# Gathering the last stage's first tiles after the blocks that hold their rows, and weighting them on VectorE

## What was changed

It touches four places.

In the beginning VectorE fills a new tile `nought` with zeros, in the row of memsets. SP stores it to the last three blocks of `y_dram` (three stores of 160 KB), after the last logits and ahead of the first expert's weights. ACT waits for these stores before its first relu.

After the routing, between `admit(0, 0)` and `copy_block(0, 0)`, VectorE computes in eight steps, for each tile, the number of the furthest block that holds one of the rows of this or an earlier tile, as two counts: of even and of odd blocks (`last_block`). To keep what these need, one routing step writes to a new tile (`upto`) and not in place. SP's load of expert 6 waits for `table_ready` 3 and not 2.

At the start of stage three POOL no longer waits for all stores. For each of the tiles 0, 1 and 2 (`LEAD = 3`) it reads the two counts into registers, waits until `y_out[0]` and `y_out[1]` have reached them, and does a small multiplication into `mark`; then the two gathers. Tile 3's gathers wait for all stores. The wait for `b_hidden` stays in front.

ACT's waits for all stores and its `first_part` of the tiles 0 to 2 go. VectorE does that weighting instead (`combine_alone`: wait for the gathers, multiply in place, then `combine`). On PE `keep_warm(36)` goes, and `turn_tile(0)` moves ahead of the wait for w_in.

```diff
+            sp.wait_ge(rows_set, 1)
+            for b in range(NBLK - UNREAD, NBLK):
+                sp.dma_start(y_dram[b * P:(b + 1) * P], nought[:]).then_inc(y_zeroed, 16)
+
             for e in range(E):
                 if e == E - LATE:
-                    sp.wait_ge(table_ready, 2)
+                    sp.wait_ge(table_ready, 3)
...
-            for u in range(2):
-                pool.wait_ge(y_out[u], 16 * ((NBLK + 1 - u) // 2) + 16)
             pool.wait_ge(b_hidden, 2 * NBLK + R)
+            pool.wait_ge(table_ready, 3)
+
+            def blocks_of(t):
+
+                even = pool.value_load(last_block[0:1, 0, t:t + 1], min_val=0, max_val=NBLK // 2)
+                odd = pool.value_load(last_block[0:1, 1, t:t + 1], min_val=0, max_val=NBLK // 2)
+                pool.wait_ge(y_out[0], even * 16 + 32)
+                pool.wait_ge(y_out[1], odd * 16 + 16)
+                step(pool.tensor_tensor(mark[:], half[:], half[:], ALU.mult))
 
             def gather_y(t):
+                if t < LEAD:
+                    blocks_of(t)
+                elif t == LEAD:
+                    for u in range(2):
+                        pool.wait_ge(y_out[u], 16 * ((NBLK + 1 - u) // 2) + 16)
                 pool.wait_ge(s_x2, done(t - R))
...
+            act.wait_ge(y_zeroed, 16 * UNREAD)
             relu(0, 0)
...
-            for u in range(2):
-                act.wait_ge(y_out[u], 16 * ((NBLK + 1 - u) // 2) + 16)
-            first_part(0, 0, 0)
-            first_part(1, 1, 0)
-            first_part(2, 0, 1)
             softmax(0, 0)
...
+            dve.memset(nought[:], 0.0).then_inc(rows_set, 1)
             dve.memset(state[:], 0.0).then_inc(rows_set, 1)
...
             admit(0, 0)
+            step(dve.tensor_scalar(reach_i[:], incl[:], float(P - 1), None, ALU.add))
+            step(dve.tensor_scalar(reach_i[:], reach_i[:], P.bit_length() - 1, None, ALU.logical_shift_right))
+            step(dve.tensor_copy(reach[:], reach_i[:]))
+            step(dve.tensor_tensor(reach[:], reach[:], nblk[:].unsqueeze(2).broadcast_to([P, E, NT]), ALU.add))
+            step(dve.tensor_reduce(furthest[:, 1], reach[:].rearrange("p e t -> p t e"), AX, ALU.max))
+            step(dve.tensor_scalar(furthest[:, 0], furthest[:, 1], -1.0, None, ALU.add))
+            step(dve.tensor_copy(furthest_i[:], furthest[:]))
+            dve.tensor_scalar(last_block[:], furthest_i[:], 1, None, ALU.logical_shift_right
+                              ).then_inc(table_ready, 1)
             copy_block(0, 0)
...
+            def combine_alone(t, u, turn):
+
+                dve.wait_ge(s_gathered[u], 32 * turn + 32)
+                step(dve.tensor_scalar(yab[:, u, 0], yab[:, u, 0], top_w[:, 0, t:t + 1], None, ALU.mult))
+                combine(t, u)
...
-            combine(0, 0)
+            combine_alone(0, 0, 0)
             copy_xT(0, s_turned, s_xT)
 
             dve.wait_ge(wout_in, 16)
             dve.tensor_tensor(wout_sb[:], wout_sb[:], g_sb[:].unsqueeze(2).broadcast_to([P, FT, DM]),
                               ALU.mult).then_inc(wout_scaled, 1)
-            combine(1, 1)
+            combine_alone(1, 1, 0)
             copy_xT(1, s_turned, s_xT)
-            combine(2, 0)
+            combine_alone(2, 0, 1)
...
+            turn_tile(0)
             pe.wait_ge(win_in, 48)
-            keep_warm(36)
-            turn_tile(0)
             in_layer(0, 0)
```

More of the change, by code:

```diff
@@ L38 @@
 HALF = F // 2
+LEAD = 3
+UNREAD = 3
 QUART = HALF // 2
@@ L92, in build @@
         block_expert = place("block_expert", [P, NBLK], I32)
+        last_block = place("last_block", [P, 2, NT], I32)
+        mark = place("mark", [P, 1])
         stats = place("stats", [P, 16])
@@ L132, in build @@
         xT1 = place("xT1", [P, 3, P])
+        nought = place("nought", [P, DM])
         aT = place("aT", [P, NT, H])
@@ L173, in build @@
         nblk = place("nblk", [P, E])
+        reach = place("reach", [P, E, NT])
+        reach_i = place("reach_i", [P, E, NT], I32)
+        upto = place("upto", [P, E, NT])
+        furthest = place("furthest", [P, 2, NT])
+        furthest_i = place("furthest_i", [P, 2, NT], I32)
         cumb = place("cumb", [P, E])
@@ L215, in build @@
         small_in = sem("small_in")
+        y_zeroed = sem("y_zeroed")
         consts = sem("consts")
@@ L500, in _ @@
             pool.sem_inc(s_rs, R)
-            gather_y(0)
-            gather_y(1)
-            gather_y(2)
+            for t in range(LEAD):
+                gather_y(t)
             for t in range(NT):
-                if t + 3 < NT:
-                    gather_y(t + 3)
+                if t + LEAD < NT:
+                    gather_y(t + LEAD)
                 power(t)
@@ L511, in _ @@
         def _(act):
-            for s in (xT_ready, decay_ready, b_ysb, s_part, s_exp, s_sq, s_osb):
+            for s in (xT_ready, decay_ready, b_ysb, s_exp, s_sq, s_osb):
                 act.sem_inc(s, R)
+            act.sem_inc(s_part, R + LEAD)
             act.sem_inc(b_relu, R)
@@ L677, in _ @@
             dve.wait_ge(gate_rows, 4)
-            dve.wait_ge(rows_set, 3)
+            dve.wait_ge(rows_set, 4)
             dve.tensor_tensor(ends_row[:, 0, 1:NCH].unsqueeze(2), mc[:, 0:NCH - 1, P - 1:P],
@@ L804, in _ @@
             step(dve.tensor_tensor_scan(cumb[:], ones[:, 0:E], nblk[:], 0.0, ALU.mult, ALU.add))
-            step(dve.tensor_tensor(incl[:], incl[:], tot[:], ALU.subtract))
-            step(dve.tensor_tensor(pos[:], incl[:].rearrange("p e t -> p t e"),
+            step(dve.tensor_tensor(upto[:], incl[:], tot[:], ALU.subtract))
+            step(dve.tensor_tensor(pos[:], upto[:].rearrange("p e t -> p t e"),
                                    ps_r[:, 0:NT * E].rearrange("p (t e) -> p t e", t=NT), ALU.add))
@@ L897, in combine @@
                                          in1=yab[:, u, 0], op0=ALU.mult, op1=ALU.add).then_inc(s_x2, 1)
-            base3 = steps[0]
+            def combine_alone(t, u, turn):
+                dve.wait_ge(s_gathered[u], 32 * turn + 32)
+                step(dve.tensor_scalar(yab[:, u, 0], yab[:, u, 0], top_w[:, 0, t:t + 1], None, ALU.mult))
+                combine(t, u)
+            base3 = steps[0] + LEAD
             def solu(t, u):
@@ L947, in _ @@
                               ALU.mult).then_inc(wout_scaled, 1)
-            combine(1, 1)
+            combine_alone(1, 1, 0)
             copy_xT(1, s_turned, s_xT)
-            combine(2, 0)
+            combine_alone(2, 0, 1)
+            assert steps[0] == base3
             solu(0, 0)
@@ L1012, in logits @@
                 last.then_inc(logits_done, 1)
-            pe.wait_ge(rows_set, 3)
+            pe.wait_ge(rows_set, 4)
             pe.wait_ge(wgn_in, 48)
```

## The computation

```python
# 1. a gated recurrent attention (mLSTM), per head: C and n fade by exp(f) and take in v k^T and k
y[:, :, t] = sigmoid(o_gate) * (C @ q) / max(|n . q|, 1)
# 2. a mixture of 8 experts, 2 for each token, the gate with noise
noisy = x @ w_gate + log1p(exp(x @ w_noise)) * noise
top2_w = softmax over the two largest
out[token] = sum over its two experts e of top2_w * (relu(x @ w1[e]) @ w2[e])      # F = 1024
# 3. a dense layer with a SoLU and a norm without bias
h = x @ w_in                      # 320 -> 1024
solu = h * softmax(h)
ln = (solu - mean) / sqrt(var + 1e-6) * g_ln
result = ln @ w_out               # 1024 -> 320
```

## The kernel as it stood

| | |
|---|---|
| median of three runs | 579.95 us (579.08 to 581.56) |
| the profiled execution | 582.91 us, of which the span of its instructions is 581.2 us |
| PE busy | 538.9 us (93% of the span) |
| DVE, ACT, POOL busy | 229.0, 134.7, 100.0 us |
| mean granted clock of PE | 0.977 |
| stage two ends on PE | 433.54 us |
| first product of stage three starts | 443.96 us |

### Its profile

One profiled execution on the slowest core, in us unless ns is written; L12 is line 12 of the kernel. 1 busy time (PEld: TensorE's weight loads), 2 busy tenths in 40 slices (PEclk: granted clock), 3 DMA queues, 4 the chain that ended last, 5 costly groups with the idle time before them and its releaser, 6 DMA issues.

```text
span 581.2 us, 8810 instructions
## 1 busy us (share of the span) xinstructions
PE 538.9 (93%) x2735; PEld 364.8 (63%) x2736; DVE 229.0 (39%) x502; ACT 134.7 (23%) x283; POOL 100.0 (17%) x121
## 2 busy tenths in 40 slices
PE   2699994489999999999999999999998999999996
PEld 2688993366656666666656666666675465565654
DVE  6197886931121213121211212131102656556643
ACT  3435453001111111111111111111111223323222
POOL 2425540121011001100110110010006112213000
PEclk9999998589999999999999999999998999999999
DMA  5957853557777721101100111010062111111100
GB/s 169 285 166 236 240 177 117 182 177 249 235 230 219 224 107 50 38 23 38 50 25 25 50 38 35 26 50 11 23 203 81 34 34 45 56 34 47 33 23 23
DMA packets 32707, 59.68 MB, mean 103 GB/s; under 512 B 5536, under 2 KB 21888, under 8 KB 32560
## 3 DMA queue, kind: packets, MB, share of 16 engines
q1 hardware_dynamic: 24288, 42.28, 23.1%
q0 software_dynamic: 3136, 10.03, 6.2%
q10 hardware_dynamic: 5264, 7.12, 3.5%
HBM read 49.96 MB, written 9.45 MB: 102 GB/s over the span
## 4 chain that ended last, share of the span: by engine, by line
PE 86%; DVE 6%; DMA 3%; issue 2%; ACT 1%; SPq 1%; POOL 0%; DVEq 0%; POOLq 0%; ACTq 0%
PE ps_y L1134 23%; PE ps_a L1113 9%; PE ps_lr L1113 9%; PE ps_y L1185 8%; PE ps_a L1177 6%; PE ps_lr L1177 5%; PE ps_b L1123 5%; PE ps_y L1052 3%; PE ps_lr L1103 3%; PE ps_a L1103 2%; PE ps_t L1090 2%; PE ps_b L1194 2%; PE ps_a L1025 2%; PE ps_b L1034 1%; DMA mb_sb<-m_dram 1%
## 5 line engine op out<-in xcount | busy, mean ns | idle before, releaser
L1134 PE MATMUL ps_y<-w_sb,hT 128*128 x496 | 138.7, 433 | 0.5 <-DVE hT L859 0.5
L859 DVE COPY hT<-ps_b 128x512 f32<-128x512 f32 x86 | 55.4, 686 | 209.4 <-PE ps_b L1123 182.4
L1134 PEld LDWEIGHTS ps_y<-w_sb,hT 128*128 128x128 f32 x496 | 93.1, 190 | 42.8 <-issue 8.4
L475 POOL DMA_INDIRECT xg<-x_dram,token_idx x31 | 29.6, 955 | 245.1 <-PE ps_t L1090 240.2
L1113 PE MATMUL ps_a<-w_sb,xT 128*128 x128 | 57.7, 593 | 0.0
L1185 PE MATMUL ps_y<-wout_sb,hT 128*128 128x320 f32 x192 | 53.9, 433 | 1.9 <-DVE hT L859 1.9
L1113 PE MATMUL ps_lr<-w_sb,xT 128*128 x120 | 55.5, 605 | 0.0
L1185 PEld LDWEIGHTS ps_y<-wout_sb,hT 128*128 128x128 f32 x192 | 35.6, 190 | 16.1 <-DVE hT L859 2.4
L576 ACT COPY y_sb<-ps_y 128x320 f32<-128x320 f32 x31 | 13.2, 426 | 122.7 <-PE ps_y L1134 122.7
L1113 PEld LDWEIGHTS ps_lr<-w_sb,xT 128*128 128x128 f32 x120 | 21.6, 189 | 26.5 <-issue 26.5
L1113 PEld LDWEIGHTS ps_a<-w_sb,xT 128*128 128x128 f32 x128 | 23.1, 190 | 23.3 <-issue 23.3
(11 more groups left out here) (164 smaller groups left out, 559.3 us busy)
## 6 DMA issues: line engine op xcount, KB each, us to landing
w_sb<-w SPq DMA_DIRECT2D x8, 1280.0 KB, 6.2
w_sb<-w SPq DMA_DIRECT2D x16, 512.0 KB, 4.3
mb_sb<-m_dram SPq DMA_DIRECT2D x12, 512.0 KB
y_dram<-y_sb ACTq DMA_DIRECT2D x31, 160.0 KB, 1.8
kvo_sb<-kvo SPq DMA_DIRECT2D x12, 324.0 KB
qk_sb<-qk SPq DMA_DIRECT2D x24, 160.0 KB
w_sb<-w SPq DMA_DIRECT2D x16, 128.0 KB, 5.0
gate_o<-og ACTq DMA_DIRECT2D x1, 1920.0 KB, 7.6
```

The lines of the kernel that those rows point to most:

```text
L475: pool.indirect_dma_start(out=xg[:, b % 2], out_offset=None, in_=x_dram, in_offset=bass.IndirectOffsetOnAxis(ap=token_idx[:, b:b + 1], axis=0)
L859: dve.tensor_copy(hT[:, n * 4:n * 4 + 4], ps_b[:, n].rearrange("p (k s) -> p k s", s=P)).then_inc(ready, 1)
L1134: last = pe.matmul(ps_y[:, 0:DM], hT[:, k], w.rearrange("p o n -> p (o n)"), start=(k == 0), stop=(k == FT - 1))
```

## Expected

PE was taken to bound the kernel, with a 10.42 us latency chain at the seam headed by block 30's store. A seam gain of 8.2 less 0.3 added made 7.9 us: 572.1 from the 579.95 median, range 569.3 to 577.3.

## On the chip

Change in run time: -1.3%.

The changed kernel takes 575.32 us (median of 15 runs, 571.12 to 578.88), the kernel before 583.11 us (median of 15 runs, 579.08 to 585.85). The ratio is 0.987, with a 95% interval of 0.9843 to 0.9898, so it is faster by 5.9 to 9.2 us. The forecast was 7.9 us off a median of 579.95 us; with 15 runs that median moved up by 3.2 us, and the changed kernel's level with it, from the 572.1 forecast to 575.32, inside the range of 569.3 to 577.3.

What follows compares the result with a forecast made beforehand.

Steps and rivals of the forecast that it cites:

- Does block 30 matter to the first tiles?: Start of stage three: counted rows put tiles 0 to 2's last block at 24, so block 30's store costs them nothing.
- The rival that the change doesn't do what it says: Start of stage three: the tiles' last block is 30, nothing gained and reads added, some 582 us; chance 0.02.
- Reads, `mark` and first gather: POOL at tile 0: two reads and `mark` take 2.0 us (0.7 to 4.0), the first gather 0.77.
- Landing: Tile 0's second gather, beside w_in and w_out, lands 5.5 us after issue, at 432.8 (429.5 to 434.8).
- Tile 1: PE's second stage-three product starts at 441.5; its input, after w_out's scaling, comes at 440.2, so no wait.
- Tile 2 is late by 2.4 us: PE waits 2.4 us for tile 0's SoLU result, as tile 2's gathers meet w_out's scaling; the seam gives 8.2.
- The rival without a collision: Tile 2's gathers are not slowed by w_out's scaling: 10.2 less 0.3 us gained, 570.1 us; chance 0.13.
- Half clock: Forecast drops the old 1.70 us loss at tile 0; rival: PE's new gaps bring it back, 573.8 or 575.5; chance 0.22.
- Additions: Ahead of the block loop: memset costs 0.3 us; eight steps of 1.6 to 2.3 are hidden with 0.3 to 1 cover.
- Sum: Whole kernel: seam gain of 8.2 us less 0.3 for the memset, 7.9 us; chance of the forecast 0.45.
- The block loop starts over 1 us later: Sign at the block loop's start: a start over 1 us later than the expected 0.3 would prove the prediction wrong.
- Slower, at the same place: Tile 0's start: far dearer POOL register reads leave PE idle, then at half clock; 583.4 us; chance 0.04.

Runs made afterwards that it cites:

- e3: Changed kernel with constant waits for block 24 in place of POOL's register reads, register waits and `mark`: 573.59 us, ratio 0.9834 to the kernel before.
- e1: Changed kernel with POOL's wait for all 31 stores put back for tiles 0 to 2: 583.37 us, ratio 1.0014 to the kernel before.
- e0: The changed kernel itself, run again unaltered beside other runs: 575.25 us, ratio 0.9879 to the kernel before.
- e3b: Changed kernel with constant waits for block 24 in place of register reads, waits and `mark`, run again: 571.95 us, ratio 0.9787 to the kernel before.
- e8: Changed kernel with w_out loaded after tile 0's gathers and tile 1's sum ahead of w_out's scaling: 572.18 us, ratio 0.9827 to the kernel before.
- e0b: The changed kernel itself, run unaltered once more in a later group: 573.51 us, ratio 0.9807 to the kernel before.
- e5: Changed kernel with w_out loaded only after tile 0's gathers have landed: 575.26 us, ratio 0.9875 to the kernel before.
- e7: Changed kernel with VectorE's scaling of w_out moved behind tile 1's copy of xT: 579.19 us in a single run.
- e4: Changed kernel with the weighting of tiles 0 to 2 given back to ScalarE: 575.84 us, ratio 0.9889 to the kernel before.
- e8b: Changed kernel with w_out after tile 0's gathers and tile 1's sum ahead of the scaling, run again: 571.19 us, ratio 0.9772 to the kernel before.
- e6: Kernel before without its 36 `keep_warm` products at the seam: 584.65 us, ratio 1.0032 to the kernel before.
- e2: Kernel before with only the additions ahead of the last stage, whose old form stays: 583.73 us, ratio 1.0003 to the kernel before.

## Review

### Why the prediction was right, step by step

- *Does block 30 matter to the first tiles?* No, as counted: the computed counts let all three tiles pass by 430.0, before block 30's result was there (432.59), e3 with a constant 24 has the gain, and e1 with a wait for all has none of it. The rival that the change doesn't do what it says falls.
- *Reads, `mark` and first gather:* forecast 2.0 + 0.77 from `b_hidden`; the profile has 424.79 less 422.33, 2.46. A `mark` costs 0.19 and not 0.58.
- *Landing:* forecast 5.5; it was 6.33 (426.09 to 432.42, in the chain of waits), 6.18 in e0, and 8.07 in e3. The row I took it from had only one stream of weights beside it. PE waited 0.88 and not 0.3.
- *Weighting:* 0.39, forecast 0.4. *Tile 1:* 6.37 us behind tile 0's product, forecast 6.4, with no wait for the scaling.
- *Tile 2 is late by 2.4 us:* this step failed. PE went from the turn of tile 2 (446.35) straight to the SoLU result (446.90). I had the gather wait for tile 0's `x2` and then the reads, 2.77 us; but `blocks_of(t)` stands ahead of that wait in `gather_y`, so the third `mark` was begun at 429.79, and the first gather went out at 434.19, 0.8 us after the sum (forecast 2.77). It was through before the scaling began (435.30). The second gather, and not the first, took 3.47 us beside the scaling, and was still in time: VectorE's weighting at 440.94 waited for its own copy of xT. The forecast seam of 8.2 us is 9.8 in the trace, 1.6 us too small: the 2.4 us that did not come, less the 0.6 by which tile 0 was later than forecast, less 0.2 of smaller terms. By its own terms the forecast's sum should also have had tile 2's landing at 443.7 (440.2 and 3.54) and not 443.5. The rival without a collision gave the right sum for the wrong cause: the collision happened and cost nothing.
- *Half clock:* tile 0's product runs at full clock in all three profiles of the changed kernel, so the 1.70 us are gained as assumed. Half of the rival is true elsewhere: the last product of the kernel ran partly at half clock in one of the three, at 1.7 us. It is also there in e3, e3b and e8, and in none of the others.
- *Additions:* the second scan of the gates starts at 8.72 in place of 8.39 us, the 0.3 of the memset. The eight steps took from 117.72 to 119.69, 1.97 us, forecast 1.6 to 2.3, and left 0.18 us in front of `copy_block(0, 0)`; I had said 0.3 to 1. That cover is not there in every execution. Of the twelve profiles with the eight steps, PE releases the copy in seven; in e0b, e5 and e8 the copy comes straight behind VectorE's steps and costs nothing, and in e3 and e7 PE has turned block 0 so early that it waits 0.6 us longer for the copy (1.34 and 1.30 in place of 0.74). So the sign that I had named, a copy released by PE, fails in five of twelve. In the changed kernel's first profile:

```profile
119.51 0.18 DVE L906 TENSOR_SCALAR last_block<-furthest_i 128x24 int32<-128x24 int32 x1
119.87 0.56 DVE L872 COPY xT<-ps_t 128x384 f32<-128x384 f32 x1 [0.18 <-PE ps_t L1135]
```

In e7's:

```profile
120.12 0.18 DVE L906 TENSOR_SCALAR last_block<-furthest_i 128x24 int32<-128x24 int32 x1
120.21 0.55 DVE L872 COPY xT<-ps_t 128x384 f32<-128x384 f32 x1
120.90 1.13 PE L1148 MATMUL ps_a<-tail_sb,xT 64*128 64x256 f32 x8 [1.30 <-DVE xT L872]
```

- *Sum:* 8.2 less 0.3 against 9.8 less 0.3 and what the clock gives back. The measured 5.9 to 9.2 us holds 7.9; it doesn't hold 9.5, and agrees with the trace's seam only with the 1.7 us of the last product off, which one of the changed kernel's three profiles shows. So the total of 7.9 was hit in part by luck: the seam was forecast 1.6 us too small, and a loss of about that size, whose cause is not settled, made up for it. "The block loop starts over 1 us later" is no usable sign. PE's turn of block 0 began 0.7 us earlier in this profile, at 119.34, and between 118.3 and 122.4 in the twelve profiles with the additions (three of them, e1, e4 and e8b, over 1.3 us later than before's 120.05); but e6, without the additions, began at 122.96. This scatter hides the memset.
- *Slower, at the same place:* the first pair of reads, with its waits, takes 1.7 us, not over 6, and the marks of tiles 1 and 2 come 0.02 us behind the gather before them, so their reads cost POOL nothing. It falls.

### What to carry to other kernels

A stage that gathers from what the stage before has stored needs, for its first tiles, only the rows that these touch: look who writes them and when, and wait for that count. The gain is the whole latency chain (store, issue, landing, two vector operations), taken out from behind the last block, and it ends where the next thing is late: here the landing beside two other loads, which the order of these loads can move. When a helper has several waits, write down their order before you add their costs; mine was a sum where the code had a maximum.

### What the runs showed of the hardware

- A register read on POOL (TENSOR_LOAD) takes 0.28 to 0.50 us in the profile's list for its line; the first two, with register arithmetic and waits, take 1.7 us from `b_hidden` (dated by SP's issue of w_in) to `mark`.
- A gather that POOL issues while VectorE's 2.8 us `tensor_tensor` (both inputs in SBUF) runs takes 2.60 to 3.59 us in place of 0.95 in all nine profiles that have one (before, the changed kernel's three, e1, e2, e6, e8, e8b). Of those that began up to 0.4 us ahead of it, two took 0.95 (e3, below, and e3b), and one took 4.00 (e4). What the ten stretched ones share is their end: 0.81 to 0.88 us after the end of the scaling.

```profile
436.56 0.95 POOL L512 DMA_INDIRECT yab<-y_dram,slot_idx  x1 [0.30 <-issue]
436.93 2.83 DVE L987 TENSOR_TENSOR wout_sb<-wout_sb,g_sb 128x2560 f32<-128x2560 f32 x1 [1.23 <-DMA wout_sb<-w_out]
```

  In e4, where the gather began first too:

```profile
437.94 4.00 POOL L515 DMA_INDIRECT yab<-y_dram,slot_idx  x1 [5.42 <-DVE x L937]
438.27 2.82 DVE L993 TENSOR_TENSOR wout_sb<-wout_sb,g_sb 128x2560 f32<-128x2560 f32 x1
```

  The Trainium skill, SBUF — State Buffer, "Who interferes with whom", says that the issue order decides who blocks; e3 agrees and e4 does not, so that stays open. Its inference that a `tensor_tensor` leaves descriptor generation alone does not hold for these indirect gathers; whether it is the read of their indices that waits, no run here shows.
- VectorE's small weighting and sum of a tile (0.38 and 0.55 us) stretch a gather as well: in seven profiles (the changed kernel's three, e5, e7, e8, e8b) one issued beside them took 1.07 to 1.56 us and ended 0.23 to 0.27 us after the sum. In e3b one issued 0.08 us after the sum's start took 0.94, and the sum 0.61.
- The gathers of tiles 0 and 1, of 160 KB each, land 2.8 to 3.5 us after issue with no weights moving (before). The second gather of tile 0 takes 4.1 to 4.2 beside w_in alone, 6.2 to 8.1 beside w_in and w_out.
- Waits of PE of 0.5 to 1.0 us ahead of tile 0's turn (with 0.70 behind it) were followed by full clock in four profiles and by a product of 7.09 us in one (e3); waits of 1.2 to 1.9 us by 7.12 to 8.73 in four (before, e2, e7, and e5 at tile 1), but the 2.10 us of e4 by full clock; 8.3 to 8.6 us of idling by 7.8 (e1, e6). The same program meets it in one execution and not in the next.
